# A gated recurrence and a feed-forward layer on one core: the first tile multiplied in unsplit f32, its gate and drive formed side by side, a new order for the first two windows, other span widths

**Profiler page.** How to read it: one execution, slowest core, us unless ns; L and a number is a source line. 1 busy time by engine, 2 the same in 40 slices (tenths; PEclk the granted TensorE clock), 3 DMA queues, 4 the chain that set the end, 5 groups by cost and what they waited for, 6 DMA issues and landing times.

```text
span 998.7 us, 12877 instructions
## 1 busy us (share of the span) xinstructions
PE 990.8 (99%) x4376; PEld 820.4 (82%) x4376; DVE 865.9 (87%) x1304; ACT 874.2 (88%) x1543; POOL 0.2 (0%) x4
## 2 busy tenths in 40 slices
PE   8999999999999999999999999999999999999998
PEld 5888788888888888888888888888888888888887
DVE  6998988989898898898898989889898888888775
ACT  6988989988988988998998998898899899888886
POOL 0000000000000000000000000000000000000000
PEclk8999999999999999999999999999999999999999
DMA  7202101200200210210120021021021012000100
GB/s 243 79 11 55 71 1 43 85 1 21 86 21 1 85 43 1 84 43 1 43 85 1 4 81 43 1 85 43 1 63 65 1 39 83 1 1 1 43 1 39
DMA packets 14433, 42.37 MB, mean 42 GB/s; under 512 B 1568, under 2 KB 4640, under 8 KB 14368
## 3 DMA queue, kind: packets, MB, share of 16 engines
q1 hardware_dynamic: 14224, 41.56, 12.4%
q10 hardware_dynamic: 144, 0.00, 0.0%
HBM read 29.10 MB, written 12.45 MB: 42 GB/s over the span
## 4 chain that ended last, share of the span: by engine, by line
PE 96%; ACT 2%; DVE 1%; issue 1%; DMA 0%; SPq 0%; ACTq 0%; DVEq 0%
PE acc L833 17%; PE acc L834 17%; PE acc L832 17%; PE chain L832 9%; PE chain L833 8%; PE chain L834 8%; PE cross L833 4%; PE cross L834 4%; PE cross L832 4%; PE side L832 2%; PE side L833 2%; PE side L834 2%; DMA w_in_near<-w_in_pairs 0%; ACT g L342 0%; ACT gate L280 0%
## 5 line engine op out<-in xcount | busy, mean ns | idle before, releaser
L833 PE MATMUL acc<-g_lo,w_out_hi 128*128 128x512 f32 (+1 forms) x768 | 297.4, 387 | 0.0
L832 PE MATMUL acc<-g_hi,w_out_lo 128*128 128x512 f32 (+1 forms) x768 | 297.4, 387 | 0.0
L834 PE MATMUL acc<-g_hi,w_out_hi 128*128 128x512 f32 (+1 forms) x768 | 297.4, 387 | 0.0
L663 DVE TENSOR_TENSOR g_lo<-g,g_hi 128x512 fp32r<-128x512 f32 (+1 forms) x384 | 261.5, 681 | 8.5 <-ACT g_hi L367 0.5
L367 ACT CAST g_hi<-g 128x512 fp32r<-128x512 f32 (+1 forms) x384 | 235.1, 612 | 37.1 <-DVE g L648 31.5
L360 ACT ACTIVATE g<-g 128x512 f32<-128x512 f32 (+1 forms) x384 | 240.6, 626 | 3.9
L648 DVE SCALAR_TENSOR_TENSOR g<-g,h 128x512 f32<-128x512 f32 (+1 forms) x264 | 180.8, 685 | 45.8 <-ACT g L360 42.8
L342 ACT ACTIVATE g<-h 128x512 f32<-128x512 f32 (+1 forms) x264 | 162.9, 630 | 28.0 <-DVE h L623 25.6
L832 PEld LDWEIGHTS acc<-g_hi,w_out_lo 128*128 128x128 f32 x768 | 144.1, 188 | 29.1 <-issue 0.2
L833 PEld LDWEIGHTS acc<-g_lo,w_out_hi 128*128 128x128 f32 x768 | 144.1, 188 | 28.7
L834 PEld LDWEIGHTS acc<-g_hi,w_out_hi 128*128 128x128 f32 x768 | 144.1, 188 | 28.6
(11 more groups left out here) (71 smaller groups left out, 931.3 us busy)
## 6 DMA issues: line engine op xcount, KB each, us to landing
gate<-f_logit_chunks SPq DMA_DIRECT2D x20, 512.0 KB, 3.8
y<-x_chunks SPq DMA_DIRECT2D x20, 512.0 KB, 4.2
out_chunks<-result SPq DMA_DIRECT2D x10, 1024.0 KB, 4.3
w_out_f<-w_out_pairs SPq DMA_DIRECT2D x8, 256.0 KB, 4.9
w_in_near<-w_in_pairs SPq DMA_DIRECT2D x10, 128.0 KB, 4.7
gate<-f_logit_chunks SPq DMA_DIRECT2D x4, 240.0 KB, 4.3
y<-x_chunks SPq DMA_DIRECT2D x4, 240.0 KB, 4.6
out_chunks<-result SPq DMA_DIRECT2D x1, 960.0 KB, 5.1
```

The costliest lines, as they stand in the source:

```text
L663: nc.vector.tensor_tensor(g_lo[:, t, 0:cols], g[:, t, 0:cols], g_hi[:, t, 0:cols].bitcast(f32), ALU.subtract).then_inc(g_lo_ready[t], 1)
L832: nc.tensor.matmul(dst, w_lo, v_hi, start=start, stop=False, skip_group_check=more)
L833: nc.tensor.matmul(dst, w_hi, v_lo, start=False, stop=False, skip_group_check=more)
L834: return nc.tensor.matmul(dst, w_hi, v_hi, start=False, stop=stop, skip_group_check=more)
```

**Timings so far.**

| | before |
|---|---|
| device time, median of 3 | 999.58 us |
| the profiled execution's own time | 1000.44 us |
| its span | 998.7 us |
| TensorE (PE) busy | 990.8 us, 99% |
| VectorE (DVE) busy | 865.9 us, 87% |
| ScalarE (ACT) busy | 874.2 us, 88% |
| share of TensorE in the chain that ended last | 96% |
| mean granted clock of TensorE | 0.997 |

**Computes.**

```python
sig = 1.0 / (1.0 + np.exp(-f_logit))
f = lower_bound + (1.0 - lower_bound) * sig
i = 1.0 - f
for t in range(S):                       # S = 6080, D = 256, B = 2
    h = f[:, t] * h + i[:, t] * x[:, t]
    y[:, t] = h

hid = y.reshape(B * S, D) @ w_in         # w_in 256 x 2048
g = np.where(hid >= 1, hid, np.where(hid <= -1, 0.0, (hid + 1) ** 2 / 4))
out = g @ w_out                          # w_out 2048 x 256
```

**Change tried.** The first tile (window 0) is multiplied directly from the raw f32 weights and tokens, one matmul for each of its eight half products in place of three passes, so its weights are split only in window 1, all seven strips at once, after their sums are formed. ScalarE takes sigmoid(-f_logit), the complement s'; the gate is then 1 + (lb - 1)·s', written by ScalarE to the free tile `g`, and the drive (1 - lb)·s'·x is formed by VectorE from s' itself, beside the gate; the scan adds it instead of subtracting a negated one. The orders of ScalarE, VectorE and TensorE from the start to the end of window 1 are new, the loads of `x` for the second span wait for more, the warm-up has 22 matmuls instead of 32, and the second batch ends in two spans of width 496 (spans 9 and 11) where it had 512 and 480.

```diff
--- before.py
+++ after.py
@@ -13,7 +13,8 @@
 SPANS = 12
-FULL, SHORT = 512, 480
+FULL, FIRST_SHORT, LAST_SHORT = 512, 480, 496
 BANK = 512
-WARM_UP = 32
+WARM_UP = 22
 TERMS = 7
 NEAR = 5
@@ -36,3 +37,5 @@
 def width(q):
-    return SHORT if q in (0, SPANS - 1) else FULL
+    if q == 0:
+        return FIRST_SHORT
+    return LAST_SHORT if q in (SPANS - 1 - BATCH, SPANS - 1) else FULL
@@ -45,4 +48,3 @@
 def first_token(q):
-    n = q // BATCH
-    return 2 * FULL * n - (2 * (FULL - SHORT) if q % BATCH == 0 and n else 0)
+    return sum(2 * width(p) for p in range(q % BATCH, q, BATCH))
@@ -67,2 +69,3 @@
         one_minus_lb = sbuf("one_minus_lb", [P, KT], f32)
+        lb_minus_one = sbuf("lb_minus_one", [P, KT], f32)
         carry = sbuf("carry", [P, BATCH, KT], f32)
@@ -170,2 +173,5 @@
+        def first_gate(k):
+            return g[:, 2 * k:2 * k + 2].rearrange("p n c -> p (n c)")
         def first_bank(t):
@@ -228,5 +234,10 @@
                 load(q, 0, gate, f_logit, f_loaded)
+                load(q, 1, gate, f_logit, f_loaded)
+                sp.wait_ge(y_terms_ready, 2)
+                sp.wait_ge(odd_zero_ready, 1)
+                sp.wait_ge(o_terms_ready, 1)
                 sp.wait_ge(carry_saved, 1)
+                for t in COLUMNS:
+                    sp.wait_ge(h_ready[t], 1)
                 load(q, 0, y, x, x_loaded)
-                load(q, 1, gate, f_logit, f_loaded)
                 load(q, 1, y, x, x_loaded)
@@ -269,9 +280,11 @@
             def forget_half(k, n):
+                cols = slice(n * width(0), (n + 1) * width(0))
                 act.wait_ge(f_first[k][n], 16)
-                cols = slice(n * width(0), (n + 1) * width(0))
-                nc.scalar.activation(gate[:, k, cols], gate[:, k, cols], ACT.Sigmoid).then_inc(sigmoid_ready, 1)
+                nc.scalar.activation(gate[:, k, cols], gate[:, k, cols], ACT.Sigmoid,
+                                     scale=-1.0).then_inc(sigmoid_ready, 1)
                 act.wait_ge(sigmoid_ready, 2 * k + n + 1)
-                act.wait_ge(one_minus_ready, 1)
-                nc.scalar.activation(gate[:, k, cols], gate[:, k, cols], ACT.Identity, bias=lb[:, k:k + 1],
-                                     scale=one_minus_lb[:, k:k + 1]).then_inc(f_ready, 1)
+                act.wait_ge(one_minus_ready, 2)
+                nc.scalar.activation(first_gate(k)[:, cols], gate[:, k, cols], ACT.Identity, bias=1.0,
+                                     scale=lb_minus_one[:, k:k + 1]).then_inc(f_ready, 1)
@@ -285,2 +298,7 @@
                 nc.scalar.copy(w_in_hi[:, j, 0:4], staged(j)[:, 0:4]).then_inc(blocks_hi_ready, 1)
+            def first_sums_high():
+                act.wait_ge(sums_ready, 4)
+                nc.scalar.copy(w_in_hi[:, 0], staged(0)).then_inc(sums_hi_ready, 1)
@@ -364,3 +382,3 @@
                 act.wait_ge(g_ready[t], w + 1)
-                if w and (t in (H11, H12) or w == PAIRS * SPANS - 1):
+                if w and (t in (H11, H12) or w in (1, PAIRS * SPANS - 1)):
                     act.wait_ge(used[t], w)
@@ -384,2 +402,20 @@
+            def opening():
+                relu_first(0, H11)
+                square(0, H11)
+                relu_first(0, H21)
+                out_high(0)
+                square(0, H21)
+                g_high(0, H11)
+                odd_high(0)
+                relu_first(0, H22)
+                square(0, H22)
+                g_high(0, H21)
+                blocks_high(2)
+                relu_first(0, H12)
+                square(0, H12)
+                g_high(0, H22)
+                sigmoid(1, 0)
+                sigmoid(1, 1)
             def first_window(j):
@@ -387,4 +423,3 @@
                 square(j, H11)
-                if j:
-                    g_high(j - 1, H12)
+                g_high(j - 1, H12)
                 out_high(j)
@@ -398,5 +433,5 @@
                 g_high(j, H21)
-                if j == 0:
-                    sigmoid(1, 0)
-                if j:
+                if j == 1:
+                    first_sums_high()
+                if j > 1:
                     sums_high(j - 1)
@@ -414,4 +449,2 @@
                 g_high(j, H22)
-                if j == 0:
-                    sigmoid(1, 1)
                 if j == 5:
@@ -474,11 +507,10 @@
                 forget_half(0, n)
-            blocks_high(0)
             forget_half(1, 0)
             even_high(0, slice(0, 1))
+            forget_half(1, 1)
             odd_zero_high()
-            forget_half(1, 1)
+            blocks_high(1)
             even_high(0, slice(1, 2))
-            odd_high(0)
-            blocks_high(1)
-            for j in range(PAIRS):
+            opening()
+            for j in range(1, PAIRS):
                 first_window(j)
@@ -502,3 +534,3 @@
             def blocks_low(j):
-                dve.wait_ge(blocks_hi_ready, j + 1)
+                dve.wait_ge(blocks_hi_ready, j)
                 nc.vector.tensor_tensor(w_in_lo[:, j, 0:4], staged(j)[:, 0:4], w_in_hi[:, j, 0:4].bitcast(f32),
@@ -516,2 +548,7 @@
+            def first_sums_low():
+                dve.wait_ge(sums_hi_ready, 1)
+                nc.vector.tensor_tensor(w_in_lo[:, 0], staged(0), w_in_hi[:, 0].bitcast(f32),
+                                        ALU.subtract).then_inc(sums_lo_ready, 1)
             def sums_low(j):
@@ -536,6 +573,22 @@
-            def drive_half(k, n):
+            def first_drive(k, n):
                 cols = slice(n * width(0), (n + 1) * width(0))
+                dve.wait_ge(sigmoid_ready, 2 * k + n + 1)
                 dve.wait_ge(x_first[k][n], 16)
-                negated_input(k, cols, 2 * k + n + 1, 1)
+                nc.vector.scalar_tensor_tensor(out=y[:, k, cols], in0=gate[:, k, cols], scalar=one_minus_lb[:, k:k + 1],
+                                               in1=y[:, k, cols], op0=ALU.mult,
+                                               op1=ALU.mult).then_inc(drive_ready, 1)
+            def first_scan(k, n):
+                cols = width(0)
+                at = slice(n * cols, (n + 1) * cols)
+                dve.wait_ge(f_ready, 2 * k + n + 1)
+                dve.wait_ge(drive_ready, 2 * k + n + 1)
+                if n:
+                    dve.wait_ge(y_ready, 2 * k + 1)
+                    start = y[:, k, cols - 1:cols]
+                else:
+                    start = carry[:, 0, k:k + 1]
+                nc.vector.tensor_tensor_scan(y[:, k, at], first_gate(k)[:, at], y[:, k, at], start, ALU.mult,
+                                             ALU.add).then_inc(y_ready, 1)
@@ -681,6 +734,21 @@
+            def opening():
+                activated_first(0, H11)
+                odd_zero_low()
+                activated_first(0, H21)
+                out_low(0)
+                g_low(0, H11)
+                odd_low(0)
+                activated_first(0, H22)
+                save(0)
+                g_low(0, H21)
+                blocks_low(2)
+                activated_first(0, H12)
+                g_low(0, H22)
+                forget_tile(1, 0)
+                drive(1, 0)
             def first_window(j):
                 activated_first(j, H11)
-                if j:
-                    g_low(j - 1, H12)
+                g_low(j - 1, H12)
                 if j == 2:
@@ -694,6 +762,3 @@
                 g_low(j, H11)
-                if j == 1:
-                    sums(0)
-                if j:
-                    sums(j)
+                sums(0 if j == 1 else j)
                 if j + 2 < PAIRS:
@@ -702,3 +767,5 @@
                 g_low(j, H21)
-                if j:
+                if j == 1:
+                    first_sums_low()
+                if j > 1:
                     sums_low(j - 1)
@@ -710,6 +777,4 @@
                 g_low(j, H22)
-                if j == 0:
-                    forget_tile(1, 0)
-                    drive(1, 0)
                 if j == 1:
+                    sums(1)
                     scan(1, 0, 0)
@@ -795,2 +860,3 @@
             nc.vector.tensor_scalar(one_minus_lb[:], lb[:], -1.0, 1.0, ALU.mult, ALU.add).then_inc(one_minus_ready, 1)
+            nc.vector.tensor_scalar(lb_minus_one[:], lb[:], 1.0, -1.0, ALU.mult, ALU.add).then_inc(one_minus_ready, 1)
             dve.wait_ge(constants_ready, 1)
@@ -798,16 +864,12 @@
             for n in range(2):
-                drive_half(0, n)
-                scan(0, 0, n)
-            blocks_low(0)
+                first_drive(0, n)
+                first_scan(0, n)
+            for n in range(2):
+                first_drive(1, n)
+                first_scan(1, n)
+            blocks_low(1)
             even_low(0, slice(0, 1))
-            drive_half(1, 0)
-            scan(0, 1, 0)
-            odd_zero_low()
-            drive_half(1, 1)
-            scan(0, 1, 1)
             even_low(0, slice(1, 2))
-            odd_low(0)
-            save(0)
-            blocks_low(1)
-            for j in range(PAIRS):
+            opening()
```

(43 more changed lines are left out.)

**Forecast.** TensorE was taken as the bound, waiting for the recurrence in the first 30 us and full afterwards. Gains of 3.7 to 4.8 us, taken as 4.2 from 999.58, gave 995.4 us, range 993.5 to 998.2.

**After the run.** The kernel needs nearly the same time, 0.45% less.

| | before | after |
|---|---|---|
| device time, median | 999.44 us (999.08 to 999.77) | 994.92 us (994.58 to 995.99) |
| the profiled execution's own time | 1000.44 us | 994.58 us |
| its span | 998.7 us | 992.8 us |
| PE, DVE, ACT busy | 990.8, 865.9, 874.2 us | 986.2, 865.9, 872.6 us |

Six runs each; the ratio is 0.9955, 95% interval 0.9945 to 0.9965. The change is 0.45% of the time and clear of the noise.

The account below looks back on a forecast made before the run.

Parts of the forecast that it names:

- the weight split: Before the scans: pair 0's split leaves ScalarE and VectorE; with the gate step gone, last half scan ends 2.7 us earlier.
- The start of window 1: TensorE after the first tile: window 1 starts at about 15.5 instead of 21.26 us, 5.7 us sooner.
- The raw products: Window 0 on TensorE: eight unsplit matmuls, one to four passes each, cost 1.8 to 7.0 us against 5.2 for 24 passes.
- The drive that no longer waits for the gate: Before the scans: the drive no longer waits for the 0.79 us gate step; part of the 2.7 us.
- The clock: TensorE at the start: half clock from about 15.3 us before; after the change, short idle stretches only and full clock.
- The strongest way to the other side: At the start: half clock during eight four-pass raw matmuls, window 1 at 22.4, time 1000.7 us; chance of slower 0.05.
- VectorE as a brake: From 36 to 45 us: VectorE, 99% busy, can hold the gain down to its own 3.7 us.
- 4.2 us: Whole kernel: the total gain taken, from a sum of 3.7 to 4.8 us.
- the last g_lo: Pair 0, from the ScalarE and VectorE queues: comes at about 26.1 instead of 29.83 us, 3.7 us sooner.
- the 4.8 us: TensorE on pair 0: its products end at 27.4 instead of 32.24 us.
- Equal columns, equal time: Spans of 496 instead of 512 and 480: total columns unchanged, tail lengthened by under 0.1 us.

**Why the prediction was right, and where its sum was not.**

Forecast were 995.4 us, in a range of 993.5 to 998.2, and a faster kernel; measured were 994.92 us against 999.44.

**The main cause.** The last half scan of the first tile (window 0) starts 2.5 us sooner, at 11.16 instead of 13.68 us, and 2.1 of them come from taking the splits of weights and tokens out from among the scans in VectorE's queue. With the raw tile kept and only these splits put back there (that of the first weights being done twice then), the last half scan started at 13.25 and the kernel took 997.78 us, 2.9 us more than the 994.92 us of the changed kernel. Among runs that kept the full clock it is 997.21 against 995.05, 2.2 us; the rest is the clock, which fell in 6 of its 10 runs. The forecast named the weight split among what leaves the scans, and said of the token splits only that the raw products need none; they are 1.3 of the 2.0 us. The raw f32 matmul by itself pays little or nothing: with the splits among the scans it stood 0.5 us ahead of three passes at window 2, and the times show no gain (997.21 and 997.16 us at full clock). By the order of the code, it is what allows the splits to move, since nothing in window 0 waits for them any more. Splits moved behind the scans with three passes kept were not tried; window 0 would then have had to wait for them.

**The start of window 1, right.** The engines' queues laid anew gave the last scan's end at 12.2 us and the start of window 1, the second tile of products, at about 15.5; the trace has 12.38 and 15.62. The raw products were allowed the time of one to four fp32r matmuls (one is 0.22 us) for lack of a row; they took 0.85 us each, four times 0.213. The Trainium skill, "FP8 and Floating Point Precision", section "TensorE Precision Notes", says that true FP32 takes four passes through the array; the measured time agrees.

**The drive that no longer waits for the gate, right only together with the rest.** Forming the scan's input (the drive) beside the gate was named as one of the two things that shorten the scans. Alone, in the kernel before, it won nothing (999.76 against 999.31 us): VectorE went from a token split straight into the next drive, with the gate long there. In the changed kernel, where those splits are gone, it is on the path and worth 0.8 us (995.69 us with the gate first again).

**The clock, right as a mechanism and small as a term.** The profiled kernel before shows a granted clock of 0.83 from 15 to 16 us and then 0.50, the 1.2 GHz level, in the stretch from 14.7 to 16.3 us in which TensorE stood idle and behind it, and 1.00 again from 23 us, after TensorE had been busy since 16.3. The changed kernel shows 1.00, the 2.4 GHz level, and its longest idle stretch there is 0.7 us. The strongest way to the other side, eight raw matmuls at half clock, did not come. But with the clock held by filler matmuls in the kernel before, only 0.2 us was won in the medians (999.10 against 999.31). In part ScalarE and VectorE set the pace there: window 1 started 1.5 us sooner than in the profile before, window 2 only 1.1 us. Above all the clock does not fall so far in each run: 23 of 41 runs of before show a mean of 1.000. The profiled one was a bad one, 1.0 us above the median of 999.44, and the forecast took its whole start for what each run has. The Trainium skill, "TensorE: Matmul & The Clock Gate", "What's actually happening", has the throttled state as the default that activity releases; the profile before agrees in both directions, 0.50 behind the idle stretch and 1.00 again behind the busy one.

**VectorE as a brake, wrong.** The sum was cut from 4.8 to 4.2 us because VectorE is 99% busy from 36 to 45 us. It is as busy after the change, and TensorE still never waits there: the lead is 5.03 us at window 2 and 5.04 us at window 9. Its one wait for VectorE behind the scans is inside window 1, 0.62 us for the last g_lo (the low part of the activation) of the first pair of hidden columns, and the 4.8 us had it in. That g_lo, put at 26.1 us, ended at 25.73, although VectorE had stood idle ahead of it for 0.53 us until the inputs of the second span were loaded, a wait that the forecast does not name. With the splits put back among the scans both waits are there too, with three passes neither is; no run took them away in the changed kernel. A busy share of 99% says that the engine has work queued, not that another waits for it.

**Equal columns, equal time, wrong.** This is the step that failed outright. Two spans (stretches of tokens) of width 496 were taken to cost what 512 and 480 cost, but for a tail under 0.1 us longer. A window takes 10.20 us at 512, 9.75 at 480 and 9.90 at 496, so eight windows of each kind save 8 x (10.20 + 9.75 - 19.80) = 1.2 us, and the tail behind them gives back 0.3 us: the lead is 6.3 us at the last window and 5.9 us at the end. With the widths alone put back the kernel took 996.16 us, 1.2 more in the medians and 1.0 in the profiled spans.

So the forecast came close partly by luck, by errors that offset each other. Its 4.2 us missed 0.8 us of VectorE's brake and 0.9 us of the widths net of the tail, which makes the 5.9 us of the profiled spans; the medians differ by 1.4 us less, 1.0 of it because the profiled execution of before was slow for its kernel, 0.3 because that of after was fast for its own. Around the main cause, at full clock, the steps are: 999.15 us before, 1.1 less for the widths, 0.8 less for new orders and the drive while the splits stand among the scans (997.21), 2.2 less for the splits moved behind (995.05). They were taken on different chips, on which the kernel before differs by 0.2 us at full clock (999.24 and 999.02), so each is that uncertain. How the second step divides was not measured, and the 0.8 us of the drive in the changed kernel are no further term: they lie within these.

**What to carry to other kernels.**

Look for what stands in the queue of the engine that runs the serial part: taking two microseconds of splits from between the scans was worth more than any faster step beside them, and a shorter step outside that queue (the gate) was worth nothing until they were gone. An operation that is slower for its engine (0.85 us for 0.65) can pay when it needs no preparation from the busy one. When work is moved behind, look which loads wait for it: here the next tokens came 0.5 us late. Before counting a clock loss or a wait that a single profile shows, compare that execution's own time and clock with the median.

**What the runs showed of the hardware.**

- The time between fp32r matmuls is not in proportion to the columns: windows of 45 matmuls give 226.7 ns at 512 columns, 220.0 at 496 and 216.7 at 480. The first step of 16 columns saves 6.7 ns, as 16 columns at 2.4 GHz would, the second only 3.3. What holds it up was not isolated.
- An unsplit f32 matmul of 480 columns takes two instructions and 0.85 us, where one fp32r matmul takes 0.22 and the three of a split product 0.65 us; the split of one token operand takes 0.6 us on ScalarE and 0.65 us on VectorE.
- The profile before shows a granted clock of 1.00 for the first 5 us, while the weight loads of back-to-back warm-up matmuls are 0.43 us apart until 5.4 us, twice the 0.21 to 0.22 us of later ones.
- The same idle stretch ahead of the second channel tile (1.6 us in the kernel before, 1.7 with three passes in the new order) was followed by a granted clock of 0.50 in the one profile and 1.00 in the other, and one of 2.5 us, with the raw tile and the splits put back, by 1.00 too; mean clocks of 0.997 to 1.000 within the runs of one kernel say that it also differs from run to run.
